# Interleaving short and long MLP tasks at the batch borders of a fused attention, MLP and expert kernel

**Profiler page.** How to read it: one execution, slowest core, us unless ns; L and a number is a source line. 1 busy time by engine, 2 the same in 40 slices (tenths; PEclk the granted TensorE clock), 3 DMA queues, 4 the chain that set the end, 5 groups by cost and what they waited for, 6 DMA issues and landing times.

```text
span 1098.7 us, 20001 instructions
## 1 busy us (share of the span) xinstructions
PE 1050.1 (96%) x7142; PEld 920.0 (84%) x7142; DVE 513.9 (47%) x1022; ACT 469.9 (43%) x914; POOL 370.6 (34%) x341
## 2 busy tenths in 40 slices
PE   6999899999989999998999999899989999999997
PEld 5666799999769989986999997899978888888885
DVE  4675554445444444444454443322275543254642
ACT  5776543444454344445434433322214433244531
POOL 5454222624501553441064334068501111121111
PEclk9999999999999999999999999999999999999999
DMA  7887151535251542616052322432056444154621
GB/s 166 188 183 188 39 126 55 138 92 130 93 130 36 144 115 85 160 49 174 12 147 67 93 76 72 145 134 78 1 198 201 137 134 159 39 200 133 211 75 41
DMA packets 110729, 127.52 MB, mean 116 GB/s; under 512 B 67229, under 2 KB 67229, under 8 KB 110624
## 3 DMA queue, kind: packets, MB, share of 16 engines
q1 hardware_dynamic: 104480, 114.54, 36.7%
q0 software_dynamic: 3600, 11.01, 3.1%
q10 hardware_dynamic: 2544, 0.59, 0.2%
HBM read 88.16 MB, written 10.22 MB: 90 GB/s over the span
## 4 chain that ended last, share of the span: by engine, by line
PE 82%; SPq 6%; ACT 3%; DVE 3%; issue 3%; DMA 2%; POOL 0%; POOLq 0%; ACTq 0%; DVEq 0%
PE mlp_banks L697 19%; PE mlp_banks L689 18%; PE p_down L1387 11%; PE p_up L1387 11%; PE aux L647 6%; PE score_banks L623 5%; PE score_banks L630 5%; PE p_turn L1414 2%; DMA mlp_rows<-z_rows 1%; PE aux L590 1%; PE p_x L1381 1%; DVE stat L939 1%; PE mlp_banks L672 1%; SPq L291 1%; ACT u_hi L843 1%
## 5 line engine op out<-in xcount | busy, mean ns | idle before, releaser
L794 ACT ACTIVATE ex<-score_banks,stat 128x576 f32<-128x576 f32 x132 | 97.8, 741 | 178.0 <-DVE stat L939 178.0
L469 POOL CAST w_hi<-stage 128x1024 fp32r<-128x1024 f32 x64 | 66.6, 1040 | 288.1 <-PE mlp_banks L689 240.4
L689 PE MATMUL mlp_banks<-u_hi,w_hi 128*128 128x320 f32 (+1 forms) x512 | 157.0, 307 | 3.7 <-ACT u_hi L843 3.3
L697 PE MATMUL mlp_banks<-hid_hi,w_hi 128*128 128x320 f32 (+1 forms) x512 | 158.5, 309 | 0.9 <-DVE hid_lo L987 0.9
L948 DVE SCALAR_TENSOR_TENSOR ex<-score_banks,stat,ex 128x576 f32<-128x576 f32 x132 | 107.7, 816 | 107.0 <-ACT stat L798 105.7
L474 POOL TENSOR_TENSOR w_lo<-stage,w_hi 128x1024 fp32r<-128x1024 f32 (+1 forms) x70 | 154.1, 2203 | 4.8
L689 PE MATMUL mlp_banks<-u_hi,w_lo 128*128 128x320 f32 (+1 forms) x512 | 151.4, 296 | 0.0
L697 PE MATMUL mlp_banks<-hid_lo,w_hi 128*128 128x320 f32 (+1 forms) x512 | 151.3, 296 | 0.0
L697 PE MATMUL mlp_banks<-hid_hi,w_lo 128*128 128x320 f32 (+1 forms) x512 | 151.3, 296 | 0.0
L689 PE MATMUL mlp_banks<-u_lo,w_hi 128*128 128x320 f32 (+1 forms) x512 | 151.3, 295 | 0.0
L987 DVE SCALAR_TENSOR_TENSOR hid_lo<-mlp_banks,hid_hi 128x256 fp32r<-128x256 f32 (+1 forms) x128 | 58.4, 456 | 113.5 <-ACT hid_hi L845 112.8
(11 more groups left out here) (237 smaller groups left out, 1812.6 us busy)
## 6 DMA issues: line engine op xcount, KB each, us to landing
stage<-in_moe_w_ch SPq DMA_DIRECT2D x64, 512.0 KB, 3.7
w_raw<-in_moe_w SPq DMA_DIRECT2D x64, 512.0 KB, 5.1
q_tiles<-q_parts SPq DMA_DIRECT2D x30, 320.0 KB, 3.9
q_tiles<-q_parts SPq DMA_DIRECT2D x60, 160.0 KB, 4.2
k_tiles<-k_parts SPq DMA_DIRECT2D x60, 144.0 KB, 3.4
raw_q<-in_q SPq DMA_DIRECT2D x32, 128.0 KB, 3.1
raw_v<-in_v SPq DMA_DIRECT2D x32, 128.0 KB, 2.9
raw_k<-in_k SPq DMA_DIRECT2D x28, 128.0 KB, 2.7
```

Source lines behind the costliest of these rows:

```text
L469: nc.gpsimd.tensor_copy(w_hi[:, n % RING], stage[:, n % 2]).then_inc(w_upper, 1)
L689: last = nc.tensor.matmul(bank[:, 0:w], ch1(a, g, d, c), of[:, d, cols], start=(d == 0 and n == 0), stop=(d == KC - 1 and n == 2))
L697: last = nc.tensor.matmul(bank[:, 0:w], ch2(a, g, q, c), of[:, q, 0:w], start=(q == 0 and n == 0), stop=(q == QUARTER - 1 and n == 2))
L794: nc.scalar.activation(ex_of(n), score_of(n), ACT.Exp, bias=stat[:, n % 4, 0:1], scale=-1.0).then_inc(exp_done, 1)
```

**Timings so far.**

| | before |
|---|---|
| time, median of three | 1099.58 us |
| profiled execution, its own time | 1100.43 us |
| span of the profile | 1098.7 us |
| TensorE matmul busy | 1050.1 us (96%) |
| VectorE busy | 513.9 us (47%) |
| ScalarE busy | 469.9 us (43%) |
| GpSimd busy | 370.6 us (34%) |
| chain that ended last, TensorE | 82% |
| mean granted TensorE clock | 0.997 |

**Computes.**

```python
scores = scale * np.matmul(q, k.transpose(0, 1, 3, 2))
thresh = np.max(scores, axis=-1, keepdims=True) - tau
scores = np.where(scores >= thresh, scores, -1000000000.0)
attn = np.exp(scores - max); attn = attn / (sum + 1e-09); out = attn @ v
# MLP over x = attention output, rows by D
xt = x.transpose(0, 2, 1)
h = xt @ U @ V                          # U: 576x32, V: 32x576
u = x + h.transpose(0, 2, 1)
ch = np.maximum(u @ w_ch1, 0.0) @ w_ch2
z = u + ch
# experts, top 1 or the expert of the row before
logits = z @ w_gate; local = sigmoid(z @ w_local)
out = p[e] * (np.maximum(z @ w1[e], 0.0) @ w2[e])
```

**Change tried.** The list of MLP tasks gets a new order. A helper takes one task from each of two lists in turn. At the end of batches 0 and 1 the last four hidden tasks take turns with gate, logits and rows of the first half; the last four channel tasks, gate and logits of the second half and the other rows are left for the next batch. There the left channel tasks take turns with the first four mixed tasks, the left short ones with the first four hidden tasks, and the first four channel tasks with the second four mixed tasks. Batch 0 has nothing left to it. Batch 2 starts in the new way and ends in the plain one, and batch 3 is plain. The plan of tasks by step is changed at the starts (FIRST_STEPS), with the same number of tasks, 237, in the same 108 steps.

So that the new order can hold, g4 gets a buffer of its own in place of part of hid_hi, and the gate's copy waits for the first two stores of rows. The buffers z, o_cols, w_gate and spare get smaller: two clears fall away, the gate's weights have 16 columns for 32, and the last block's transposes take 64 rows.

```diff
+def taking_turns(*lists):
+    return [task for row in itertools.zip_longest(*lists) for task in row if task is not None]
 def mlp_tasks():
-    tasks = []
+    tasks, left = [], []
     for b in range(B):
+        def quarter(kind, k, r):
+            return [(b, kind, k, r, c) for c in range(KC)]
         rows = [(b, "rows", 0 if i < BLOCKS[0][1] else 1, i, 0) for i in range(NT)]
+        gate, logits = ([(b, kind, k, 0, 0) for k in range(2)] for kind in ("gate", "logits"))
         tasks.append((b, "token_mix", 0, 0, 0))
-        if b:
-            tasks += waiting
-        tasks += [(b, "mixed", k, 0, c) for k in range(2) for c in range(KC)]
+        if b < B - 1:
+            tasks += taking_turns(left[:KC], quarter("mixed", 0, 0))
+            tasks += taking_turns(left[KC:], quarter("hidden", 0, 0))
+            tasks += taking_turns(quarter("channel", 0, 0), quarter("mixed", 1, 0))
+        else:
+            tasks += left + quarter("mixed", 0, 0) + quarter("mixed", 1, 0) + quarter("hidden", 0, 0) + quarter("channel", 0, 0)
         for r in range(NQ):
             for k in range(2):
-                tasks += [(b, "hidden", k, r, q) for q in range(QUARTER)]
-                tasks += [(b, "channel", k, r, c) for c in range(KC)]
-        tasks += [(b, "gate", k, 0, 0) for k in range(2)]
-        tasks += [(b, "logits", k, 0, 0) for k in range(2)]
-        tasks += rows[:SPLIT_ROWS]
-        waiting = rows[SPLIT_ROWS:]
-    return tasks + waiting
+                if (r, k) not in ((0, 0), (NQ - 1, 1)):
+                    tasks += quarter("hidden", k, r) + quarter("channel", k, r)
+        if b < B - 2:
+            tasks += taking_turns([gate[0], logits[0]] + rows[:BLOCKS[0][1]], quarter("hidden", 1, NQ - 1))
+            left = quarter("channel", 1, NQ - 1) + [gate[1], logits[1]] + rows[BLOCKS[0][1]:]
+        else:
+            tasks += quarter("hidden", 1, NQ - 1) + quarter("channel", 1, NQ - 1) + gate + logits + rows[:SPLIT_ROWS]
+            left = rows[SPLIT_ROWS:]
+    return tasks + left
...
+THREES = {2: (15, 20, 25, 30), 3: (15, 17, 20, 22, 25, 27, 30, 32)}
+FIRST_STEPS = (2, 2, 3, 4, 2, 3, 2, 3, 3, 2, 2, 2)
 def tasks_by_step():
...
         if b == 1:
-            want = 0 if at == 0 else 1 if at == 1 else 3 if at in (6, 15, 17, 26) else 2
+            want = min(at, 2)
         else:
-            want = 4 if at == 0 else 3 if at in (3, 5, 6, 8, 15, 17, 24, 26) else 2
+            want = FIRST_STEPS[at] if at < len(FIRST_STEPS) else 3 if at in THREES[b] else 2
...
             elif kind == "logits":
+                pe.wait_ge(act_task, emptied(BY_ACT, INDEX[b, "gate", k, 0, 0]))
...
             elif kind == "gate":
+                if k == 1 and b < B - 2:
+                    act.wait_ge(rows_stored[0], 16 * (3 * b + 1))
+                    act.wait_ge(rows_stored[1], 16 * (2 * b + 1))
```

More of the change, by code:

```diff
@@ L1 @@
+import itertools
 import concourse.bass as bass
@@ L27 @@
 SCALE = DH ** -0.5
+GATES = 16
 ROWS = [P] * (NT - 1) + [REST]
@@ L137 @@
 FIRST_LOAD = STEP_OF[INDEX[B - 1, "mixed", 1, 0, KC - 1]] + 1
-SPARE = 80
+SPARE = 1
 LEFT_ROWS = range(len(TASKS) - 2, len(TASKS))
@@ L160, in attention_and_mlp @@
     k_tiles = sb("k_tiles", [P, 2, 2, S], F32R)
-    o_cols = sb("o_cols", [P, PAD])
+    o_cols = sb("o_cols", [P, S])
     u4 = sb("u4", [P, NT, 4, RANK])
     v4 = sb("v4", [P, S], F32R)
+    g4 = sb("g4", [P, D], F32R)
     stat = sb("stat", [P, 4, 2])
@@ L177, in attention_and_mlp @@
     z_rows = sb("z_rows", [P, 2, D])
-    w_gate = sb("w_gate", [P, KC, P // KC])
+    w_gate = sb("w_gate", [P, KC, GATES])
     tau = sb("tau", [P, 6])
@@ L182, in attention_and_mlp @@
     ident, gates = A.ident, A.gates
-    g4 = hid_hi[:, 0:2, :].rearrange("p a b -> p (a b)")[:, 0:D]
     v_rows = z[:, 0:S]
@@ L281, in attention_and_mlp @@
     PADS = 3
-    CLEARS = 17
+    CLEARS = 15
     CONSTS = 8
@@ L427, in gpsimd @@
         for buf in (raw_q[0:REST, :, NT - 1, 1], raw_q[REST:P, :, NT - 1, 0], raw_k[REST:P, :, NT - 1], ident[:], first_k[DH:P, 0:2].bitcast(F32), first_k[0:DH, 2:4].bitcast(F32),
-                    raw_v[REST:P, 0, NT - 1], raw_v[REST:P, 1, NT - 1], ex[:, :, S:PAD], u4[REST:P, NT - 1], x[REST:P, NT - 1], gates[:], w_gate[:], z[:, KC * S:], o_cols[:, S:PAD], least[:], den[:]):
+                    raw_v[REST:P, 0, NT - 1], raw_v[REST:P, 1, NT - 1], ex[:, :, S:PAD], u4[REST:P, NT - 1], x[REST:P, NT - 1], gates[:], w_gate[:], least[:], den[:]):
             if done:
@@ L654, in turn_out @@
             for n, c in enumerate(range(*BLOCKS[k])):
-                last = nc.tensor.transpose(aux[:, 512 * k + n * P:512 * k + (n + 1) * P], o_cols[:, c * P:(c + 1) * P], ident[:])
+                last = nc.tensor.transpose(aux[0:ROWS[c], 512 * k + n * P:512 * k + (n + 1) * P], o_cols[:, c * P:c * P + ROWS[c]], ident[:])
             last.then_inc(o_turned, 1)
@@ L701, in task @@
                 for d in range(KC):
-                    last = nc.tensor.matmul(bank[d * (P // KC):(d + 1) * (P // KC), 0:w], w_gate[:, d], z_at(k, d, 0, w), start=True, stop=True)
+                    last = nc.tensor.matmul(bank[d * (P // KC):d * (P // KC) + GATES, 0:w], w_gate[:, d], z_at(k, d, 0, w), start=True, stop=True)
             elif kind == "logits":
+                pe.wait_ge(act_task, emptied(BY_ACT, INDEX[b, "gate", k, 0, 0]))
                 for n, i in enumerate(range(*BLOCKS[k])):
@@ L709, in task @@
                 for d in range(KC):
-                    last = nc.tensor.transpose(bank[:, d * P:(d + 1) * P], z_at(k, d, n * P, P), ident[:])
+                    last = nc.tensor.transpose(bank[0:ROWS[r], d * P:(d + 1) * P], z_at(k, d, n * P, ROWS[r]), ident[:])
             last.then_inc(task_done, 1)
@@ L839, in task @@
             if kind == "token_mix":
-                nc.scalar.activation(g4, bank[:, 0:D], ACT.Copy).then_inc(act_task, 1)
+                nc.scalar.activation(g4[:], bank[:, 0:D], ACT.Copy).then_inc(act_task, 1)
             elif kind == "mixed":
@@ L1713, in build @@
         A.gates = keep.enter_context(nc.sbuf_tensor("gates", [P, B * NT, E + 1], F32))
-        A.z = keep.enter_context(nc.sbuf_tensor("z", [P, KC * S + REST], F32))
+        A.z = keep.enter_context(nc.sbuf_tensor("z", [P, KC * S], F32))
         A.x = keep.enter_context(nc.sbuf_tensor("x", [P, NT, D], F32))
```

**Forecast.** TensorE was taken to bound the stage, losing time only at the batch borders. The sum was 1099.6 - 12.9 (borders) - 0.5 (start of batch 0) + 1 (new gate waits) = 1087.2 us; predicted 1087 us, range 1083 to 1093 us.

**Outcome.** Run time stayed within half a per cent, down by 0.24%.

The changed kernel takes 1098.05 us (median of 20 runs, 1096.11 to 1100.63) against 1100.38 us before (20 runs, 1099.11 to 1101.94). The ratio is 0.9976 with a 95% interval from 0.9969 to 0.9984: faster, by 2.3 us, where 12.6 us were predicted from a start of 1099.6.

A forecast was written before the change was run, and what follows sets the result against it.

The forecast's parts named there:

- TensorE bounds the stage and loses time at the borders: TensorE busy 140.00 of 140.00 us between borders, losing 7.34 us at the border of batches 0 and 1, 7.01 at the next.
- the side changes matter nothing: The narrower gate and smaller clears add no work of weight and take nothing off TensorE's path.
- the start of batch 0 saves little, about 0.5 us: First mixed tasks have no left tasks to alternate with; TensorE waits there for attention's copies; 0.5 us saved.
- the last border keeps its waits: The last batch border keeps the plain task order, and so its waits.
- Every short task at those two borders gets a long one behind it, so the bank of two tasks ago is empty by the time it is asked for: At the first two borders, taking turns moves bank waits under work, with the same matmuls; 12.9 us saved.
- About 0.7 us of waits to stay at each border: At the two changed borders about 0.7 us of TensorE waits each remain, so 14.3 - 1.4 = 12.9 us is saved.
- 1 us back for new waits where a gate follows its channel sum: Where a gate task follows its channel sum, new waits add 1 us to the time.
- The way to be slower: Late weight splits make three borders wait about 5 us each, old waits reappear elsewhere: 1104 us; slower by over 0.2%: 0.04.
- The clock's share, left in the range as 1.5 us: Granted clock of 0.97 in the first border may or may not recur: 0.03 of 50 us, 1.5 us.

**Why the prediction was right in its direction and wrong in its size.**

The main cause: the waits at a batch border did not come only from short tasks standing side by side, so the new order put other waits in the place of the old ones. TensorE has two PSUM banks for the MLP tasks, and a bank is emptied at a fixed place in the program of ScalarE and VectorE, behind the exponentials and the mask of the attention block that comes next. Idle time at a border fell from 7.3 to 4.9 us, where 0.7 us had been expected. With the step's first task emptied ahead of that chain in nine steps behind each border, and the order of the tasks left as changed, the kernel took 1092.3 us for 1098.05 us and the idle time of a border fell to 2.9 us. With the same early emptying and the plain order of before it took 1095.5 us for 1100.5 us, a gain of 5.0 us against the 2.3 us of the change itself. So the place of the emptying is shown to account for 2.0 of the 4.9 us that stayed at each border; the rest is read from the traces alone.

The prediction was 1087 us, with a range from 1083 to 1093 us; measured were 1098.05 us.

**That TensorE bounds the stage and loses time at the borders: right.** It was busy for 140.00 of 140 us between them and idle for 7.34 and 7.35 us at the two. The 7.01 us that were counted at the second left out its last wait, 0.34 us at 529 us, which lies behind the end of the window.

**That the side changes matter nothing: right.** With the plain order and all of them kept, the kernel took 1100.16 us against 1100.30 us for the one before.

**That the start of batch 0 saves little, about 0.5 us: right.** From 100 to 270 us TensorE's idle time went from 5.56 to 5.23 us: the four waits at the score matmuls, 4.0 us, are the same before and after, and a wait of 1.2 us behind them became two of 0.64 and 0.48 us.

**That the last border keeps its waits: right.** From the last three attention steps of the fourth batch to the end both kernels took 436.8 us.

**"Every short task at those two borders gets a long one behind it, so the bank of two tasks ago is empty by the time it is asked for": wrong, and this is the step that failed.** Two tasks ago of a long task is, in turn-taking, another long task, and between the two lies one short task of 0.5 to 1 us. The emptying that was hidden is now a short task's; the one that is exposed is a long task's. It takes only 0.49 us for a channel task, but it began 1.3 us late, behind the mask. So a channel task in the third place of its step waited 0.79 us and a hidden one 0.68 us. Nor was a long task in between always enough: a mixed task whose bank had last held a rows task, with a whole channel task between the two, waited 0.71 us, as the rows' copy stood behind exponentials. With VectorE serving the first task ahead of the mask, the 0.79 us went and the 0.68 us fell to 0.22 us; with ScalarE's half as well, the 0.71 us went.

**"About 0.7 us of waits to stay at each border": measured 4.9 us.** This is the term of the sum that was wrong, by 8.4 us of its 12.9 us. Waits for a bank make up 2.6 of the 4.9 us, the three just named and two of about 0.2 us. The rest is of three kinds, which no run took apart: 0.85 us before the first hidden task of the second half, which reads what VectorE has just subtracted from the last mixed bank (the plain order had four hidden and four channel tasks in between); 0.76 us at a score matmul ahead of the border, in a step that holds a logits and a hidden task and ends before the attention's copies do; and smaller ones at score matmuls, 0.36 and 0.23 us.

**"1 us back for new waits where a gate follows its channel sum": wrong in place.** No gate waits. The new waits are those above.

**Idle time seen is less than what a wait costs.** In every kernel of this case TensorE does the same 4056 matmuls from the third attention step of the second batch up to the last three of the fourth. These are the windows over that stretch, each cut at the start of the same two matmuls: before, after, after with early emptying, and the plain order with early emptying. The second figure is the time, the third TensorE's busy time, and the last but two the granted clock.

```profile
109.61:661.87 552.26, 533.27 (x4056) 487.92 (x4057) 264.85 (x584) 249.83 (x559) 196.48 (x132) 1.00 0.36 97
109.67:657.97 548.30, 533.90 (x4057) 487.70 (x4058) 263.23 (x584) 251.56 (x559) 196.51 (x132) 1.00 0.37 98
110.20:653.55 543.35, 532.90 (x4057) 487.62 (x4057) 263.18 (x584) 251.57 (x559) 196.25 (x132) 1.00 0.37 99
109.09:655.23 546.14, 531.92 (x4056) 487.16 (x4057) 264.56 (x584) 249.63 (x559) 196.09 (x132) 1.00 0.36 99
```

The change took 4.6 us of idle time out of it (18.99 to 14.40 us) and 3.96 us of time, of which 1.6 us belong to a stretch at half clock that the execution before has in it (below); 2.4 us are left. The reason is the number of waits. A matmul of a long task is shown as 0.31 us, though the next one mostly starts 0.15 us after it, and with the other kinds it is much the same, so the first part of every wait is shown as busy. Counted as each matmul's distance to the next start, less the median distance of its kind over all traces, a gap cost 0.16 to 0.25 us more than its idle time. The kernel before has 19 gaps in the stretch, with 18.98 us shown and 22.32 us lost; the changed one has 33, with 14.40 us shown and 20.32 us lost. So the many small waits gave back more than half of what was seen to go. The plain order with early emptying has 19 gaps, with 14.21 us shown and 17.46 us lost, which goes far to explain why it was 2.5 us faster than the changed kernel with as much idle time.

**The way to be slower did not come.** Late weight splits show nowhere among TensorE's waits.

**The clock's share, left in the range as 1.5 us: right in size.** In the kernel before the granted clock was 0.58 from 307 to 311 us, right behind a wait of 1.69 us for the copy of a rows task. The 443 matmuls of the border around it, from 285.16 to 353.59 us, took 68.43 us, and the same ones of the next border, at full clock, took 66.83 us, so the stretch cost 1.6 us. With the plain order and the side changes the same was seen behind the same wait at the other border, for 1.7 us. In both profiles of the changed kernel, and in the three with early emptying, the borders were at full clock.

The clock does not explain the result. Among runs with a mean granted clock of 0.999, as the two profiled executions without such a stretch have it, the medians are 1099.02 us before (5 of the 31 runs timed beside the experiments), 1096.38 us with the change (9 of 31), 1092.29 us with early emptying on top (5 of 5) and 1094.00 us with the plain order and early emptying (3 of 6). At like clock the change is worth 2.6 us, and early emptying 4.1 us in the new order and 5.0 us in the plain one. Whether shorter gaps lead to fewer such stretches is not shown: with VectorE's half of the early emptying alone, and gaps of 3.5 us in all at a border, none of six runs had a mean clock of 0.999. Nor did any run part the order of the tasks from the plan of tasks by step, which changed with it.

**What to carry to other kernels.**

Before moving long work next to short work to cover a wait, read on the engine that ends the wait what its own previous instruction was waiting for: if it stood idle for something else, its program order may be the cause, and moving one step of its program can be worth more than a new order of the tasks, here 5.0 us against 2.3 us. Compare the time between the same two instructions, not only idle time, and count the waits: many small ones cost more than they show. With two banks, taking turns here hid a short task's emptying and exposed a long one's, so the sum needs the time between the end of one long task and the start of the next, against the chain that empties it. And check, step by step, that a step with short tasks in it is still as long as the dependent chain that runs beside it.

**What the runs showed of the hardware that had not been expected.**

TensorE's clock went to half inside a stretch where it was mostly busy. These are the window ahead of it, the one over it and a later one of the same border, in the kernel before; the last figure but two is the granted clock:

```profile
300.00:307.00 7.00, 5.31 (x27) 3.37 (x26) 2.28 (x4) 3.05 (x9) 4.28 (x4) 1.00 1.00 281
307.00:311.00 4.00, 4.00 (x23) 2.57 (x23) 1.80 (x3) 2.10 (x6) 0.00 (x0) 0.58 0.80 192
317.00:324.00 7.00, 3.67 (x30) 3.56 (x30) 4.49 (x11) 4.66 (x13) 0.00 (x0) 1.00 0.14 32
```

TensorE was busy for 5.31 of 7 us, with one gap of 1.69 us, and then ran at 1.2 in place of 2.4 GHz for most of the next 4 us. The same gap at the next border of the same execution was followed by no such stretch, and neither was the least busy part of this border, from 317 to 324 us, where TensorE was busy for 3.67 of 7 us.

The Trainium skill, TensorE: Matmul & The Clock Gate, section "Part 1: The HAM clock gate (the "warmup" mystery)", says that "the default state is throttled, and activity releases the throttle". That the clock fell behind a gap and came back while TensorE was busy agrees with it. In these traces the size of a gap alone does not tell whether the clock falls: 1.69 us of idle time did it once and not the next time, and 3.33 us of it in the 7 us from 317 us on did not.
